# First feed-forward layer in three blocks of 768 tokens, with its up product from seven block products

### What is the reference?

```python
# q, k, v: (4, 8, 576, 64); x becomes 2304 tokens x 512
kv = einsum('bhsd,bhse->bhde', k, v)
out = einsum('bhsd,bhde->bhse', q, kv)
x = out / sqrt(mean(out * out, -1) + 1e-06) * g_norm

h = x @ w_in                      # w_in: 512 x 2048
g = h * tanh(log1p(exp(h)))
x = g @ w_out                     # w_out: 2048 x 512

h = x @ w2_in                     # w2_in: 512 x 1024
solu = h * softmax(h)
ln = (solu - mean(solu)) / sqrt(var(solu) + 1e-06) * g_ln
y = ln @ w2_out                   # w2_out: 1024 x 512
```

### What does the change do?

The first layer works in three blocks of 768 tokens, halved into 2 x 384, and in 8 pairs of hidden tiles, of which each is again halved. So the up product of a pair is a 2 x 2 block product over (2 halves of the input columns) x (2 hidden tiles) x (2 halves of the tokens). The first two pairs of the first block are made directly, from eight such products in four groups (up_group); all 22 others from seven (up), each of six matmuls of 384 columns, in two banks by turns; two of the seven go on in a bank that already holds another product. ScalarE and VectorE copy and add the seven into hc (keep_u1, keep_u5, keep_uv, take_u). Sums of tokens (block_sums) are made once for a block, sums of up weights (factor_sums) once for a pair. The up weights and the down weights are loaded and split anew for every pair of every block, in two buffers each. The down product takes 768 tokens with two matmuls, of 512 and of 256 columns, for each weight part; the four accumulators of 256 columns share two banks. TensorE's order is up(s), then down(s-1). Five of the seven factors of the second layer's up weights are made after the last up product of the first layer, and the token sums of the first two pairs of tiles of the second layer are made by GpSimd.

```diff
-BLOCKS = [(0, 512), (512, 512), (1024, 256), (1280, 512), (1792, 512)]
-TB = max(n for _, n in BLOCKS)
+TB = 768
+HB = TB // 2
+BLOCKS = [n * TB for n in range(T // TB)]
+NP1 = NJ // 2
+NS = NB * NP1
+ND = 2
+ORDER1 = [Q1, Q5, Q6, Q3, Q2, Q7, Q4]
...
 sync:
+            for s in range(2, NS):
+                load_raw(s)
+                load_unit(s)
...
 tensor:
-            def up(s, chunks=range(KC)):
-                for c in chunks:
-                    w = slice((j * KC + c) * P, (j * KC + c + 1) * P)
-                    last = mm3(h_ps[s % 4][:, 0:n], win_hi[:, w], win_lo[:, w], xs_hi[:, c, 0:n], xs_lo[:, c, 0:n],
-                               c == 0, c == KC - 1)
...
+            def up(s, q):
+                i, r = s // NP1, s % 2
+                if q == Q1:
+                    if s == ND:
+                        pe.wait_ge(mish_done, 4 * ND)
+                    else:
+                        pe.wait_ge(ur_done, s - ND)
+                    pe.wait_ge(wl_done, s + 1)
+                elif q == Q5 and s > ND:
+                    pe.wait_ge(u21_done, s - ND)
+                elif q == Q6:
+                    pe.wait_ge(u1_kept, s - ND + 1)
+                elif q == Q3:
+                    pe.wait_ge(u5_kept, s - ND + 1)
+                elif q == Q2:
+                    pe.wait_ge(uv_kept, s - ND + 1)
+                elif q == Q7:
+                    pe.wait_ge(u12_done, s - ND + 1)
+                elif q == Q4:
+                    pe.wait_ge(u11_done, s - ND + 1)
...
+                dst = bank[:, bank_at(s, q), 0:HB]
...
+                for c in range(2):
+                    w_hi, w_lo = wr_hi[r][:, WEIGHTS_AT[q], c, :], wr_lo[r][:, WEIGHTS_AT[q], c, :]
...
+                    f, l = c == 0 and not ONTO[q], c == 1 and q not in (Q1, Q5)
+                    nc.tensor.matmul(dst, w_hi, x_hi, start=f, stop=False, skip_group_check=True)
+                    nc.tensor.matmul(dst, w_hi, x_lo, start=False, stop=False, skip_group_check=True)
+                    last = nc.tensor.matmul(dst, w_lo, x_hi, start=False, stop=l, skip_group_check=True)
+                last.then_inc(u_done, 1)
...
             def down(s):
+                pe.wait_ge(stage_used, s + 1)
                 pe.wait_ge(glo_done, s + 1)
...
+                        for last_k, (w_x, g_x) in enumerate(((wo_hi, g_hi), (wo_hi, g_lo), (wo_lo, g_hi))):
+                            nc.tensor.matmul(acc[m], w_x[n][:, w], g_x[n][:, a, h], start=first and last_k == 0,
+                                             stop=final and last_k == 2)
+                            last = nc.tensor.matmul(acc2[m], w_x[n][:, w], g_x[n][:, a, l],
+                                                    start=first and last_k == 0 and m % 2 == 0,
+                                                    stop=final and last_k == 2, skip_group_check=True)
...
-            for s in range(2, NS):
-                down(s - 2)
-                up(s)
...
+            for j in range(4):
+                up_group(1, j)
+            down(0)
+            for s in range(ND, NS):
+                for q in ORDER1:
+                    up(s, q)
+                down(s - 1)
...
 scalar:
+            for s in range(ND, NS):
+                i, p = divmod(s, NP1)
+                keep_u1(s)
+                keep_u5(s)
+                keep_uv(s)
+                if p == 1 and i >= 1:
+                    keep_acc(i - 1)
+                if s + 1 < NS:
+                    factors_second(s + 1)
+                if p == NP1 - 1 and i + 1 < NB:
+                    for k in range(4):
+                        x_part(i + 1, k)
                 gate(s)
                 g_part(s)
+                split_out(s)
+                if s + 2 < NS:
+                    factors_first(s + 2)
+                if s == NS - 5:
                     w2_split(Q1)
+                elif s == NS - 3:
                     w2_split(Q5)
...
+            xc_first(0)
+            w2_split(Q3)
+            w2_split(Q7)
+            xc_second(0)
+            w2_split(Q6)
+            w2_split(Q2)
             nc.scalar.preload_act_table_set("natural_log_exp_and_others")
             xc_first(1)
+            w2_split(Q4)
             w2_part(0)
             keep_acc(NB - 1)
             keep_q1(0)
...
 vector:
+            for s in range(ND, NS):
+                i, p = divmod(s, NP1)
+                if p == 1 and i >= 1:
+                    keep_acc(i - 1)
+                take_u(s)
+                if s + 1 < NS:
+                    factors_second(s + 1)
+                if p == NP1 - 1 and i + 1 < NB:
+                    for k in range(4):
+                        x_part(i + 1, k)
+                g_part(s)
+                split_out(s)
+                if s + 2 < NS:
+                    factors_first(s + 2)
+                    factor_sums(s + 2)
+                if p == NP1 - 4 and i + 1 < NB:
+                    block_sums(i + 1)
```

More of the change, by code:

```diff
@@ L55 @@
         KV_AT.setdefault(STARTS[_b] - KC + _c, []).append((_b, _c))
[L56 to L63, removed]
+X_AT = {6: 0, 9: 1, 10: 2, 15: 3}
+FACTORS_AT = 12
 HF = F2 // 2
@@ L77, with after, after_pair, bank_at @@
 W2_QUARTERS = [(0, 0), (0, 1), (1, 1), (1, 0)]
+ORDER1 = [Q1, Q5, Q6, Q3, Q2, Q7, Q4]
+WEIGHTS_AT = [0, 5, 1, 4, 3, 6, 2]
+GROUPS = [(0, 1), (1, 1), (0, 0), (1, 0)]
+def after(s, q):
+    return 4 * ND + 7 * (s - ND) + ORDER1.index(q) + 1
+def after_pair(s):
+    return 4 * (s + 1) if s < ND else 4 * ND + 7 * (s - ND + 1)
+def bank_at(s, q):
+    return (7 * (s - ND) + ORDER1.index(q)) % 2
+def x_place(i, k):
+    return k if i == 0 else 4 * i + 2 + k
+def part(i, k):
+    return 4 * i + k + 1
 LOWEST = -3.4028234663852886e38
@@ L97, in build @@
         ra.close()
+        ra = ExitStack()
+        raw21 = sb("raw21", [P, 2, HF], F32, ra)
+        ra.close()
         stage = [sb(f"stage{n}", [P, UNIT]) for n in range(2)]
         gn = sb("gn", [P, 1])
-        lnv1 = sb("lnv1", [P, KC, 2 * P])
+        ra = ExitStack()
+        xk = [sb(f"xk{n}", [P, DM], F32, ra) for n in range(3)]
+        ra.close()
+        ra = ExitStack()
+        w2raw = [sb(f"w2raw{n}", [P, 2, HF], F32, ra) for n in range(2)]
+        lnv1 = sb("lnv1", [P, KC, 2 * P], F32, ra)
+        ra.close()
+        ra = ExitStack()
+        sb("w2raw_gap", [P, 2 * UNIT], F32, ra)
+        w2raw += [sb("w2raw2", [P, 2, HF], F32, ra), raw21]
+        ra.close()
+        xt = sb("xt", [P, KC, TB])
+        v2 = sb("v2", [P, HF])
         rstd = sb("rstd", [P, 4])
@@ L119, in build @@
         sb("gap", [P, 8])
+        xc_hi, xc_lo, w2_hi, w2_lo, h2 = [None] * 2, [None] * 2, [None] * 7, [None] * 7, [None] * 2
         ra = ExitStack()
[L123 to L143, removed]
@@ L144, in build @@
-        rb.close()
+        for n in range(2):
+            xc_hi[n] = sb(f"xc_hi{n}", [P, 7, 2, P], F32R, ra)
+            xc_lo[n] = sb(f"xc_lo{n}", [P, 7, 2, P], F32R, ra)
+        w2_hi[Q3] = sb("w2_hi_q3", [P, 2, HF], F32R, ra)
+        w2_lo[Q3] = sb("w2_lo_q3", [P, 2, HF], F32R, ra)
+        w2_lo[Q4] = sb("w2_lo_q4", [P, 2, HF], F32R, ra)
+        ra.close()
+        xs_hi = sb("xs_hi", [P, 7, TB], F32R)
+        xs_lo = sb("xs_lo", [P, 7, TB], F32R)
+        ra = ExitStack()
+        for q in (Q7, Q6, Q2, Q4):
+            w2_hi[q] = sb(f"w2_hi{q}", [P, 2, HF], F32R, ra)
@@ new lines, in build @@
+        for q in (Q7, Q6, Q2):
+            w2_lo[q] = sb(f"w2_lo{q}", [P, 2, HF], F32R, ra)
+        for n in range(2):
+            h2[n] = sb(f"h2_{n}", [P, F2], F32, ra)
+        ra.close()
+        wr_hi, wr_lo = [None] * 2, [None] * 2
+        for n in range(2):
+            wr_hi[n] = sb(f"wr_hi{n}", [P, 7, 2, P], F32R)
+            wr_lo[n] = sb(f"wr_lo{n}", [P, 7, 2, P], F32R)
+        raw = [sb(f"raw{n}", [P, 4, 2 * P]) for n in range(2)]
+        ra = ExitStack()
+        kvt = [sb(f"kvt{n}", [P, KH, KS, 2 * P], F32, ra) for n in range(2)]
@@ L145, in build @@
+        qs = [sb("qs0", [P, KC, S], F32, ra)]
+        sb("kv_gap", [P, 7 * 2 * P], F32, ra)
+        qs.append(sb("qs1", [P, KC, S], F32, ra))
+        kvb = [sb(f"kvb{n}", [P, KC, P], F32, ra) for n in range(2)]
+        sq = [sb(f"sq{n}", [P, DM], F32, ra) for n in range(2)]
         ra.close()
         ra = ExitStack()
[L148 to L151, removed]
@@ L152, in build @@
[L152 to L161 removed]
+        w2out_hi = sb("w2out_hi", [P, NC2 * DM], F32R, ra)
@@ L162, in build @@
+        w2out_lo = sb("w2out_lo", [P, NC2 * DM], F32R, ra)
+        e3 = [sb("e3_0", [P, KC, 2 * P], F32, ra), X[:, :, 0:2 * P]]
         lt_hi = [sb(f"lt_hi{n}", [P, NC2, P], F32R, ra) for n in range(2)]
         lt_lo = [sb(f"lt_lo{n}", [P, NC2, P], F32R, ra) for n in range(2)]
[L164 to L168, removed]
@@ L169, in build @@
-        ra.close()
+        ra.close()
+        lnv = [X[:, :, 2 * P:4 * P], lnv1]
+        hc = [sb(f"hc{n}", [P, 2, TB]) for n in range(2)]
+        wo_hi, wo_lo, g_hi, g_lo = [], [], [], []
+        for n in range(2):
```

(287 more changed lines are left out.)

303 lines of the change are left out of this document (169 added, 134 removed).

### Where does the old version spend its time?

How to read it: one execution, slowest core, us unless ns; L and a number is a source line. 1 busy time by engine, 2 the same in 40 slices (tenths; PEclk the granted TensorE clock), 3 DMA queues, 4 the chain that set the end, 5 groups by cost and what they waited for, 6 DMA issues and landing times.

```text
span 659.0 us, 8719 instructions
## 1 busy us (share of the span) xinstructions
PE 644.0 (98%) x3426; PEld 541.3 (82%) x3426; DVE 274.3 (42%) x620; ACT 289.6 (44%) x513; POOL 1.4 (0%) x9
## 2 busy tenths in 40 slices
PE   6999999999999999999999999999899999999998
PEld 5887888888888899888888888888678788888886
DVE  0797333241111311411113214547866865675461
ACT  1687444322222232222222223447866767656652
POOL 0000000000000000000000000000000000000000
PEclk9999999999999999999999999999999999999999
DMA  8962333200000000000000012002000000000001
GB/s 328 420 248 70 120 98 96 65 1 0 1 0 1 0 2 1 1 1 1 0 1 0 17 48 58 7 0 65 0 17 33 16 33 32 17 17 32 25 25 48
DMA packets 9912, 32.08 MB, mean 49 GB/s; under 512 B 1296, under 2 KB 1424, under 8 KB 9360
## 3 DMA queue, kind: packets, MB, share of 16 engines
q1 hardware_dynamic: 9872, 31.53, 13.3%
HBM read 26.81 MB, written 4.72 MB: 48 GB/s over the span
## 4 chain that ended last, share of the span: by engine, by line
PE 89%; DVE 6%; ACT 2%; issue 2%; DMA 1%; DVEq 0%; ACTq 0%
PE bank L311 24%; PE bank L312 24%; PE bank L313 24%; PE bank L455 3%; PE bank L453 3%; PE bank L454 3%; PE bank L342 3%; PE bank L328 3%; PE bank L467 2%; PE bank L352 1%; DMA kvt<-kv_pairs 1%; DVE lnv L992 1%; DVE X L992 1%; DVE lt_lo L1001 0%; DVE xc_lo L947 0%
## 5 line engine op out<-in xcount | busy, mean ns | idle before, releaser
L887 DVE TENSOR_TENSOR g_lo<-gb,g_hi 128x512 fp32r<-128x512 f32 (+1 forms) x80 | 51.1, 638 | 263.5 <-ACT g_hi L549 263.5
L542 ACT ACTIVATE gb<-bank 128x512 f32<-128x512 f32 (+1 forms) x80 | 44.4, 555 | 263.4 <-PE bank L313 263.4
L311 PE MATMUL bank<-xs_hi,win_hi 128*128 128x512 f32 (+1 forms) x320 | 118.5, 370 | 0.2
L311 PE MATMUL bank<-g_hi,wout_hi 128*128 128x512 f32 (+1 forms) x320 | 117.8, 368 | 0.0
L313 PE MATMUL bank<-xs_hi,win_lo 128*128 128x512 f32 (+1 forms) x320 | 117.8, 368 | 0.0
L312 PE MATMUL bank<-xs_lo,win_hi 128*128 128x512 f32 (+1 forms) x320 | 117.8, 368 | 0.0
L312 PE MATMUL bank<-g_lo,wout_hi 128*128 128x512 f32 (+1 forms) x320 | 117.7, 368 | 0.0
L313 PE MATMUL bank<-g_hi,wout_lo 128*128 128x512 f32 (+1 forms) x320 | 117.7, 368 | 0.0
L311 PEld LDWEIGHTS bank<-xs_hi,win_hi 128*128 128x128 f32 x320 | 60.3, 189 | 11.5 <-DVE xs_lo L834 1.5
L311 PEld LDWEIGHTS bank<-g_hi,wout_hi 128*128 128x128 f32 x320 | 60.3, 189 | 10.3 <-issue 0.3
L313 PEld LDWEIGHTS bank<-xs_hi,win_lo 128*128 128x128 f32 x320 | 60.3, 188 | 10.0
(11 more groups left out here) (103 smaller groups left out, 712.9 us busy)
## 6 DMA issues: line engine op xcount, KB each, us to landing
stage<-w_out SPq DMA_DIRECT2D x12, 512.0 KB, 3.7
kvt<-kv_pairs SPq DMA_DIRECT2D x8, 640.0 KB, 11.2
qs<-qt SPq DMA_DIRECT2D x4, 1152.0 KB, 9.5
out<-ot SPq DMA_DIRECT2D x18, 256.0 KB, 2.0
kvt<-kv_pairs SPq DMA_DIRECT2D x8, 512.0 KB, 12.1
stage<-w_in SPq DMA_DIRECT2D x8, 512.0 KB, 3.5
w2raw<-w_in SPq DMA_DIRECT2D x4, 512.0 KB, 3.6
ident<-ident_in SPq DMA_DIRECT2D x1, 64.0 KB, 9.3
```

Source lines behind the costliest of these rows:

```text
L311: nc.tensor.matmul(dst, w_hi, x_hi, start=start, stop=False)
L542: nc.scalar.activation(gb[s % 2][:, 0:n], h_ps[s % 4][:, 0:n], ACT.Mish).then_inc(g_done, 1)
L887: vec.tensor_tensor(g_lo[s % 2][:, 0:n], gb[s % 2][:, 0:n], g_hi[s % 2][:, 0:n], ALU.subtract).then_inc(glo_done, 1)
```

### How long did it take before?

| what | value |
|---|---|
| time, median of 3 runs | 660.73 us (660.48 to 661.24) |
| the profiled execution | 660.83 us, span 659.0 us |
| granted TensorE clock, mean | 0.999 |
| TensorE matmul busy | 644.0 us, 98%, 3426 matmuls |
| TensorE weight load busy | 541.3 us, 82% |
| VectorE busy | 274.3 us, 42% |
| ScalarE busy | 289.6 us, 44% |
| the chain that ended last | TensorE 89%, VectorE 6%, ScalarE 2%, issue 2%, DMA 1% |

### What was expected?

It took TensorE to bound the first layer: 16.8 us won, less 2, 1 and 3 us given back, stated as net 11 to 12 us. From 660.7 us it predicted 649 us, range 643.5 to 655.5.

### Did it help?

Change in run time: -0.73%.

The kernel takes 655.83 us (655.47 to 656.7) against 660.7 us, a ratio of 0.9927 (95% interval 0.991 to 0.9944): 4.9 us faster, where 11.7 us were forecast. The profiled execution has a span of 654.0 us, 5.0 us under the one before.

The account below looks back on a forecast made before the run.

Parts of the forecast that it names:

- 16.8 us won: First layer's up and down products on TensorE: 391.2 us before, 374.4 us after, so 16.8 us off the path.
- a 384-column matmul at 172 ns: TensorE, first layer: a matmul costs about 15 ns plus its columns, so one of 384 should step by 172 ns.
- the extra splits and sums: First layer, beside TensorE: per pair of 15.5 us, ScalarE needs some 7.5 us and VectorE 10 us, so both fit.
- The rival that it named: Two-bank turn of the up products misses its 1.03 us: 0.2 us at five turns in 22 pairs, 666 us; slower 0.05.
- 2 us at the block boundaries: First layer, between token blocks: token factors crowd VectorE, 2 us given back.
- 1 us at the start: Start of the first layer: 1 us given back.
- 3 us before the second layer: Seam between layers: five of seven weight factors, gate and copies queue behind the last up product; 3 us given back.
- 16 us of ScalarE work against 16.5 us of matmuls: Behind the last up product: queued ScalarE work of 16 us set against 16.5 us of matmuls, with VectorE answers between.

### Why was the prediction wrong, and what in it was right?

The main cause: at the seam between the layers the change turned a run without a gap into a wait of 8.8 us on TensorE, followed by matmuls at half clock. The last accumulators' copy on VectorE was queued behind a weight split, that split waited for a load, and the load waited for the last of the second layer's weight factors, which the change had moved behind the last up product of the first layer. With the copy put ahead of the split, the load freed from the last factor, and the sums of the first two tiles back on VectorE, the kernel took 647.5 us in place of 655.8, and the second layer 211.8 us in place of 220.3. That is 13.8 us under the kernel before, where 11.7 were forecast and the change alone gave 4.9: the missing gain was all at this seam.

Point by point:

- The forecast's own terms, 16.8 us won and 2, 1 and 3 us given back, make 10.8 us, and not the 11 to 12 that it states; its 649 us stands on 11.7. Measured, the same terms are 17.1 us won and 0, 1.0 and 11.1 us given back, which makes 5.0.
- The forecast priced a 384-column matmul at 172 ns from the steps at 512 and 256 columns, and the stream of the first layer at 16.8 us less. The step is 173.3 ns and the first layer's stretch went from 397.5 to 380.3 us, 17.1 us less. Right.
- It said that the extra splits and sums fit beside TensorE. VectorE's busy time in that stretch rose from 110.5 to 259.7 us and ScalarE's from 124.8 to 197.2, and TensorE still lost only 0.6 us in it. Right.
- The rival that it named was that a bank could not be taken within one product, 1.03 us. It can: in all turns together TensorE waited 0.5 us. The copy of 384 columns takes 0.49 us on ScalarE and the addition 0.56 us on VectorE. The price of that rival, 666 us, is 660.7 - 16.8 + 22 and leaves out the 6 us that the forecast itself gave back elsewhere.
- It gave back 2 us at the block boundaries and 1 us at the start. At the boundaries nearly nothing was lost, so that this term was too large, and by luck it hid 2 us of what the next one missed; the first layer began 1.0 us later.
- It gave back 3 us before the second layer. This is the step that failed: the term measured 11.1 us. It set 16 us of ScalarE work against 16.5 us of matmuls, that is, it added up the busy time of one engine, where what counted was the order of the queues; ScalarE itself stood idle there for 6.1 us, waiting for GpSimd's sums, and for 5.6 us, waiting for the load. Three things were left out. The first is the place of the copy behind a split that needs a load: with the order alone changed, the wait fell from 8.8 to 2.8 us and the second layer became 3.8 us shorter. The second is that this load can't start before the last factor is complete, since it goes into the buffer in which that factor's raw weights lie: with these weights laid over the other buffer, and the order of two loads changed with it, the wait fell to 5.0 us and the second layer became 4.0 us shorter. The third is GpSimd: its four sums take 5.8 us where VectorE takes 1.8, because the two engines hold each other up; with these sums on VectorE the wait fell to 7.2 us and the second layer became 1.7 us shorter. All three cut into the same wait, so that their shares do not add up to it.
- Behind the wait came a cost that no term had. TensorE's granted clock fell from 1.00 to 0.50 (the lower of its two levels, 1.2 GHz) at about 439 us, after some 2.5 us without a matmul, and the first nine matmuls after the gap took 3.95 us; at the step of 0.231 us just ahead of the gap they would take 2.1, so this is 1.9 us. 8.8 + 1.9 is 10.7 of the 11.1 us. Each of the three edits alone leaves a wait of 2.8 us or more, with matmuls at half clock behind it; with all three the wait is 1.2 us and the granted clock stays at 1.00.

What stays open is 2.6 us of the second layer, which takes 211.8 us with the three edits and 209.2 in the kernel before. The trace shows 1.2 us of it as the rest of the same wait. It shows 1.0 us more as a longer wait, 2.5 us in place of 1.5, before TensorE's first transposes in the second layer; ahead of it ScalarE waits 1.7 us for another load of down weights. Neither was taken away by a run.

### What carries over to other kernels?

When work is moved up to a seam, follow the last wait of the first consumer behind it through each in-order queue, instead of summing busy time: a copy that frees a bank belongs ahead of anything that waits for a load. Look up which buffers share memory, since a load into one of them starts only when the last reader of the other is done. And where a gap opens on TensorE, look at the granted clock behind it: here the matmuls at half clock added 1.9 us to a wait of 8.8.

### What did the runs show of the hardware?

- GpSimd and VectorE take turns when both read two operands from SBUF. In the kernel after the change, GpSimd's sum of 128x256 takes 0.73 us alone and 1.58 to 1.65 when it starts while such an operation of VectorE is running; VectorE's split of 128x1024 takes 1.22 us alone and 1.70 to 1.76 when it starts while a sum is running. The one that is there first keeps its pace: VectorE's split at 424.10 took its 1.22 us beside a sum that took 1.65, and GpSimd's sum at 436.90 its 0.72 us beside a split that took 1.70. The one that comes second ends as long behind the first each time: the sums 0.59 to 0.60 us behind the end of VectorE's operation (425.92 behind 425.32, 427.59 behind 427.00, 429.27 behind 428.68), VectorE's operations 1.08 to 1.09 us behind the end of a sum (427.00 behind 425.92, 428.68 behind 427.59, 438.70 behind 437.62). The Trainium skill, "GPSIMD Engine Reference", section "Specifications", says that the two share their SBUF interfaces, with contention where VectorE has two inputs from SBUF. The trace agrees. The second such meeting in the kernel after (start, duration in us):

```profile
436.90 0.72 POOL L416 TENSOR_TENSOR X<-X 128x256 f32<-128x256 f32 x1 [6.81 <-DVE xc_lo L1211]
437.00 1.70 DVE L1178 TENSOR_TENSOR w_lo_q<-raw,w_hi 128x1024 fp32r<-128x1024 f32 x1 [0.18 <-ACT w_hi L819]
437.70 1.58 POOL L418 TENSOR_TENSOR X<-X 128x256 f32<-128x256 f32 x1
```

- At a granted clock of 0.50 a 512-column matmul steps by 0.426 us (seven steps from 446.04 to 449.02 us, in the kernel after), and at 1.00 by 0.225 us (178 matmuls in 40 us, in the kernel before). The Trainium skill, "TensorE: Matmul & The Clock Gate", section "Wait — 56ns, not 53.3ns?", gives 426.7 ns for the low clock, with which the trace agrees, and 215.7 ns for the high one, which the fp32r matmuls here do not reach; the rows decide.
